# Mixing steps gathered in pairs, copies split by odd and even slot, and a float32 hash on four array tiles whose bits travel through DRAM

## The chip, the core and the metric

The kernel runs on one core of a Trainium2 chip. The core has five engines with instruction streams of their own: TensorE (PE, with its weight loads shown apart as PEld), VectorE (DVE), ScalarE (ACT), GpSimd (POOL) and SyncE (SP), which here issues the transfers. They meet through semaphores. TensorE writes to PSUM, which VectorE and ScalarE read; transfers go between DRAM and the on-chip memory (SBUF), or from SBUF to SBUF. The metric is the device time of one execution in microseconds (us).

## The reference

Three layers follow each other. The first is attention within hash buckets, over 2 x 8 heads of 768 tokens and 64 channels:

```python
q_bits = (np.einsum('bhsd,dk->bhsk', q, proj) > 0)
k_bits = (np.einsum('bhsd,dk->bhsk', k, proj) > 0)
mask = q_bucket[:, :, :, None] == k_bucket[:, :, None, :]   # a bucket is the number that 6 bits make
scores = np.where(mask, scale * np.matmul(q, k.transpose(0, 1, 3, 2)), -1000000000.0)
scores = scores - np.max(scores, axis=-1, keepdims=True)
attn = np.exp(scores)
attn = attn / (np.sum(attn, axis=-1, keepdims=True) + 1e-09)
return np.matmul(attn, v)
```

The second is a mixture of four experts, each a causal attention over 512 channels with its own projections; the two best experts of a token are weighed by a softmax of their gates. The third is a channel mix: each token is mixed with the one before it, goes through `relu(xk @ w_k)`, is squared and multiplied with `w_v`, and is gated by a sigmoid of `xr @ w_r`. All is float32.

## The kernel before

**Attention stage.** Two heads form a pair, and there are eight pairs. Step `p` of the program scores pair `p` and mixes pair `p - 1` (its probabilities times v). A step has 12 slots, six for each head: a slot scores one tile of 128 queries against all 768 keys. The text calls the six slots of one head a half. The first and the last steps stand by themselves, those between run in a loop of two steps. Every engine has its list of work by slot, written out as Python functions that emit instructions in program order; an engine never takes a later instruction first.

A slot on TensorE (`step` of the tensor block) is, before: a hash or a spreading of denominators (`sides`), the score tile (`score_tile`, L493 and L494: two products for each 384 keys), three transposes of the probabilities of two slots earlier (`turn` of half 0, L506), the mixing steps (`weigh`, L526), and three more transposes (`turn` of half 1). A mixing step takes one block of 128 keys; for it each of the pair's two heads has one float32 matmul whose result is 64 rows high, on its own part of the array. `weigh_at` says which steps a slot has: two in a head's first slot, one in each of the next four, none in the sixth.

A score tile goes to VectorE for its minimum (L635, with two small operations), then to ScalarE for the exponential (L571), then to TensorE for the transposes, and the transposed halves are copied out of PSUM by ScalarE (half 0 always, half 1 in every third slot, `turned_by_act`) or VectorE (the rest; L585 and L653). The exponential of slot s lets the scores and the transposes of slot s + 2 begin, since there are two buffers. Scores are computed from a rounded part and a rest of q and k: ScalarE makes the rounded part (L559), VectorE the rest (`lo`, L604).

The mask is added inside the score product: hash bits stand as extra rows in `qm` and `klm`, of which `qm` holds signs and `klm` large weights. The bits of the next head are computed during a head, one half of the tokens in slot 2 and the other in slot 3 (`hash_bits`, L465 to L467, three products each of rounded parts and rests), thresholded by VectorE (`keep_bits`, L611), and moved by SP.

SP issues all transfers in one order (`move`): four moves of operands within SBUF once the rest `lo` is done (L347 to L350), two of bits once they are thresholded (L352, L353), and, when the four have landed, the rest of q into the place of a moved part (`qhl<-lo`, L355). The first score of a head waits for all seven. Loads of the next q, k and v stand in the same order.

**Expert stage.** Steps `g` of 12 slots handle two experts each. The dictionary `WEIGH` names the mixing steps of each slot, (half of the queries, block of keys); a projection (`project`) fills a PSUM bank that ScalarE and VectorE empty (`e_kk`, `e_lo`) before the next one. Spare products fill slots of later steps. **Channel mix.** The change does not touch it.

## Time and profile before

| | us |
|---|---|
| median of 3 runs | 622.3 (621.46 to 622.39) |
| the profiled execution | 623.56 |
| its span, first to last instruction | 621.7 |
| TensorE busy | 571.0 (92%) |
| VectorE busy | 410.4 (66%) |
| ScalarE busy | 318.9 (51%) |
| GpSimd busy | 88.8 (14%) |
| mean granted TensorE clock | 0.983 of full speed |

Shares over the whole span mix three stages with different limits, so that a stage is read by itself: the attention stage runs to about 265 us, the expert stage to about 425, the channel mix to the end. In a row, "idle before" is time in which that engine stood still just before the instructions, and the arrow names what released it. Matmuls overlap in the array and their ends are modelled; the distance between the starts of two rows says more than the duration in either. A float32 matmul leaves two records.

### The profile page before, as it was taken

What the parts mean: (1) busy time and instruction counts of PE and PEld (TensorE: products, weight loads), DVE (VectorE), ACT (ScalarE), POOL (GpSimd) and SP (SyncE); (2) the same over time, 40 slices, a digit from 0 to 9 for tenths busy, and PEclk for the clock granted to TensorE, in tenths of its full rate; (3) what the DMA queues carried; (4) which work ended last, traced back from release to release, by engine and by line L of the source; (5) the groups of instructions that cost most, each with busy time, mean ns of one, the idle gap of its engine ahead of it and who ended that gap; (6) DMA issues with size and microseconds to landing.
All of it is one profiled execution on the core that took longest, in us unless ns stands there. A gap on an engine that the chain in (4) does not pass through costs nothing. (4 is left out here: it accounts for less than half of the span.)

```text
span 621.7 us, 9637 instructions
## 1 busy us (share of the span) xinstructions
PE 571.0 (92%) x3248; PEld 444.2 (71%) x3248; DVE 410.4 (66%) x796; ACT 318.9 (51%) x684; POOL 88.8 (14%) x97
## 2 busy tenths in 40 slices
PE   1979999999999999988989999977788989999997
PEld 1857676777677766577767878656676978988986
DVE  2797877787878788433454345546868897596472
ACT  2656777777776776434675534533652350340320
POOL 2060000000000011200050001012126340220000
PEclk9989999999999999989999999998989999999999
DMA  5554444343434453022322221100241100000001
GB/s 135 162 144 105 107 108 120 93 119 93 119 93 124 97 138 84 1 80 66 77 52 52 52 51 27 26 0 20 83 132 40 49 1 17 35 1 35 18 0 51
DMA packets 22161, 43.59 MB, mean 70 GB/s; under 512 B 3824, under 2 KB 7920, under 8 KB 22000
## 3 DMA queue, kind: packets, MB, share of 16 engines
q1 hardware_dynamic: 22128, 43.15, 26.6%
q8 instruction: 20, 0.33, 0.2%
q14 instruction: 13, 0.11, 0.1%
HBM read 16.79 MB, written 3.15 MB: 32 GB/s over the span
## 5 line engine op out<-in xcount | busy, mean ns | idle before, releaser
L571 ACT ACTIVATE prob<-score,sbias,ssc 128x768 f32<-128x768 f32 x96 | 95.5, 994 | 66.1 <-DVE sbias L638 41.0
L506 PEld LDWEIGHTS turned<-ident,prob 128*128 128x128 f32 x576 | 68.3, 142 | 50.6 <-issue 34.7
L635 DVE TENSOR_REDUCE smin<-score 128x1 f32<-128x768 f32 x96 | 91.3, 951 | 16.1 <-PE score L494 13.4
L506 PE MATMUL turned<-ident,prob 128*128 128x128 f32 x576 | 95.6, 282 | 3.1 <-DVE probT L653 2.4
L493 PE MATMUL score<-khh,qhl 128*128 128x384 f32 x192 | 71.8, 374 | 7.3 <-DMA qhl<-lo 6.1
L526 PE MATMUL mixed<-probT,v_nat 128*64 128x384 f32 x360 | 74.2, 507 | 0.0
L494 PE MATMUL score<-klm,qm 128*128 128x384 f32 x192 | 66.3, 345 | 0.0
L585 ACT COPY probT<-turned 128x384 f32<-128x384 f32 x128 | 59.2, 477 | 13.3 <-PE turned L506 12.2
L653 DVE COPY probT<-turned 128x384 f32<-128x384 f32 x64 | 35.6, 556 | 27.8 <-PE turned L506 27.8
L1398 PE MATMUL score<-m_h,wk_h 128*128 128x384 f32 x128 | 45.1, 353 | 8.5 <-DVE m_l L1516 4.5
L493 PEld LDWEIGHTS score<-khh,qhl 128*128 128x128 f32 x192 | 37.4, 195 | 9.6 <-issue 6.3
L1398 PE MATMUL score<-m_h,wk_l 128*128 128x384 f32 x128 | 44.2, 345 | 0.0
L1398 PE MATMUL score<-m_l,wk_h 128*128 128x384 f32 x128 | 44.1, 344 | 0.0
L1107 ACT ACTIVATE e_prob<-score,e_smin 128x128 f32<-128x128 f32 (+5 forms) x48 | 30.7, 640 | 26.0 <-PE turned L997 18.7
L419 POOL TENSOR_TENSOR rinv_w<-ones,rinv 128x384 f32<-128x384 f32 x16 | 13.3, 831 | 201.5 <-DVE rinv L620 201.5
L1189 DVE TENSOR_REDUCE e_smin<-score 128x1 f32<-128x128 f32 (+5 forms) x48 | 29.6, 619 | 17.7 <-PE score L985 17.7
L1539 DVE RECIPROCAL res<-res 128x512 f32<-128x512 f32 x12 | 40.2, 3353 | 0.4
L1367 POOL TENSOR_TENSOR now<-xT,mu 128x384 f32<-128x384 f32 x28 | 29.8, 1067 | 65.9 <-DVE both L1509 65.9
L1464 ACT ACTIVATE relu<-score 128x384 f32<-128x384 f32 x32 | 15.6, 488 | 43.5 <-PE score L1398 43.5
L494 PEld LDWEIGHTS score<-klm,qm 128*128 128x128 f32 x192 | 37.4, 195 | 0.0
L1398 PEld LDWEIGHTS score<-m_h,wk_h 128*128 128x128 f32 x128 | 24.8, 193 | 11.4 <-DVE wk_l L1498 5.3
L1467 ACT CAST sq_h<-sq 128x384 fp32r<-128x384 f32 x32 | 16.4, 514 | 31.2 <-DVE sq L1524 31.2
(166 smaller groups left out, 1228.5 us busy)
## 6 DMA issues: line engine op xcount, KB each, us to landing
khh<-qhl SPq DMA_DIRECT2D x32, 192.0 KB, 3.1
qk<-in_qT_dram SPq DMA_DIRECT2D x16, 192.0 KB, 3.2
qk<-in_kT_dram SPq DMA_DIRECT2D x16, 192.0 KB, 3.3
qm<-qhl SPq DMA_DIRECT2D x16, 192.0 KB, 3.5
klm<-lo SPq DMA_DIRECT2D x16, 192.0 KB, 3.7
qhl<-lo SPq DMA_DIRECT2D x16, 192.0 KB
v_nat<-in_v_dram SPq DMA_DIRECT2D x8, 384.0 KB, 3.3
out_dram<-res SPq DMA_DIRECT2D x12, 256.0 KB, 2.0
```

The lines of the kernel that those rows point to most:

```text
L493: pe.matmul(o, qhl[h][:, w], khh[h][:, cols(n)], start=True, stop=False)
L494: ins = pe.matmul(o, qm[h][:, w], klm[h][:, cols(n)], start=False, stop=True)
L506: ins = pe.transpose(turned[half][:, j * P:(j + 1) * P], prob[s % 2][:, half, j * P:(j + 1) * P], ident[:, :])
L526: ins = pe.matmul(mix_bank(p, half)[hh * D:(hh + 1) * D, 0:HALF], v_nat[pp][:, hh, j, :], probT[pp][hh][:, j, cols(half)], start=(j == 0), ...
L571: act.activation(prob[s % 2][:, :, :], score[s % 2][:, :, 0:HALF], ACT.Exp, bias=sbias[:, s % 2, :], scale=ssc[:, s % 2, :], accum_out=ssu ...
L585: act.copy(*turned_copy(p, s, half)).then_inc(probT_act, 1)
L635: dve.tensor_reduce(smin[:, b, :], score[b][:, :, 0:HALF], AX.XY, ALU.min).then_inc(min_ready, 1)
L653: dve.tensor_copy(*turned_copy(p, s, half)).then_inc(probT_dve, 1)
L1107: act.activation(e_prob[s % 2][:, 0:n], flat(s % 2)[:, 0:n], ACT.Exp, bias=e_smin[:, s % 2, :], scale=-1.0, accum_out=e_ssum[g % 2][:, h, ...
L1367: pool.tensor_tensor(now[k % 2][:, :], tokens(p, m, i), mu[:, m[1], m[2]:m[2] + 1].broadcast_to([P, HALF]), ALU.mult).then_inc(now_ready, 1)
L1398: ins = pe.matmul(o, a, b, start=(first and n == 3 * len(pairs) - 1), stop=(last and n == 0))
L1539: dve.reciprocal(res[:, t, :], res[:, t, :]).then_inc(sig_done, 1)
```

## The change

Four things change in the attention stage, and the first one also in the expert stage.

- **Gathered mixes.** A head's mixing steps stand two by two in its even slots (`weigh_at`), and both groups of transposes stand ahead of them. In the expert stage `WEIGH` puts them three by three in slots 2, 8 and 10, after all the transposes of the slot.
- **Odd-even copies.** ScalarE copies half 1 in odd slots, VectorE in even ones.
- **Float32 hash.** The hash reads q and k as loaded, in float32, with a matrix of 32 columns (24 of them in use: signs and their negatives for q and for k). The 768 tokens are cut into four quarters of 192, and each quarter's result lies in 32 rows of one PSUM bank. It stands in a head's first slot, ahead of the score. One VectorE operation thresholds all of it, with constants that VectorE sets at the start.
- **Bits by DRAM.** The quarters have to come next to each other in the rows of `qm` and `klm`. SP writes the 128 x 192 bits to a scratch in DRAM and reads 12 rows of four pieces for each of the two. In SP's order the wait for the bits and the write now stand ahead of the four moves, and the reads behind them.

On TensorE, from the end of slot 1 into slot 2 of a head in the loop, before (`turned` are the transposes, `mixed` the mixing steps, `side` the bank of the hash):

```order
L494 MATMUL score<-klm,qm 128x384
L297 REGISTER_ALU
L506 MATMUL turned<-ident,prob 128x128 x3
L526 MATMUL mixed<-probT,v_nat 64x384 x2
L299 REGISTER_ALU
L506 MATMUL turned<-ident,prob 128x128 x3
L461 REGISTER_ALU
L290 ISA
L465 MATMUL side<-qhl,hash_h 128x384
L466 MATMUL side<-qhl,hash_l 128x384
L467 MATMUL side<-lo,hash_h 128x384
```

The same engine after the change, the first slot of the second head of a step in the loop:

```order
L455 REGISTER_ALU
L458 MATMUL side<-qk,hash_f 32x192 x4
L480 REGISTER_ALU
L486 MATMUL score<-khh,qhl 128x384
L487 MATMUL score<-klm,qm 128x384
L486 MATMUL score<-khh,qhl 128x384
L487 MATMUL score<-klm,qm 128x384
L298 REGISTER_ALU
L499 MATMUL turned<-ident,prob 128x128 x3
L298 REGISTER_ALU
L499 MATMUL turned<-ident,prob 128x128 x3
L519 MATMUL mixed<-probT,v_nat 64x384 x4
```

The mixing steps no longer stand between two groups of transposes, two steps follow each other, and the hash has moved from slots 2 and 3 to the front of the first slot.

On SP, one head's transfers in the loop, before:

```order
L347 DMA khh<-qhl 64x768
L348 DMA khh<-qhl 64x768
L349 DMA qm<-qhl 64x768
L350 DMA klm<-lo 64x768
L351 REGISTER_ALU
L352 DMA qm<-bits 12x768
L353 DMA klm<-bits 12x768
L354 REGISTER_ALU
L355 DMA qhl<-lo 64x768
```

And after:

```order
L348 DMA bit_rows<-bits 128x192
L350 DMA khh<-qhl 64x768
L351 DMA khh<-qhl 64x768
L352 DMA qm<-qhl 64x768
L353 DMA klm<-lo 64x768
L354 REGISTER_ALU
L356 DMA qm<-bit_rows 12x4x192
L357 DMA klm<-bit_rows 12x4x192
L358 REGISTER_ALU
L359 DMA qhl<-lo 64x768
```

One transfer more stands first, and the two of bits read DRAM in place of SBUF.

On TensorE in the third of the expert stage's mixing steps of the program, slots 8 and 9, before (`e_qq` and `e_kk` are scores, `turned` transposes):

```order
L997 MATMUL turned<-ident,e_prob 128x128
L1020 MATMUL mixed<-e_pT,vg 64x384 x2
L982 MATMUL score<-e_kk,e_qq 128x512
L983 MATMUL score<-e_lo,e_qq 128x512
L985 MATMUL score<-later,identb 128x128
L997 MATMUL turned<-ident,e_prob 128x128 x2
L1020 MATMUL mixed<-e_pT,vg 64x384 x2
```

And after:

```order
L994 MATMUL turned<-ident,e_prob 128x128
L1017 MATMUL mixed<-e_pT,vg 64x384 x6
L979 MATMUL score<-e_kk,e_qq 128x512
L980 MATMUL score<-e_lo,e_qq 128x512
L982 MATMUL score<-later,identb 128x128
L994 MATMUL turned<-ident,e_prob 128x128 x2
```

Three blocks of keys are mixed in slot 8, none in slot 9.

The core of the diff:

```diff
-            hash_f = sb("hash_f", [P, P], F32)
-            hash_h = sb("hash_h", [P, P], F32R)
-            hash_l = sb("hash_l", [P, P], F32R)
+            hash_f = sb("hash_f", [P, QD], F32)
...
-            SPLIT_AT, BIT_AT = 0, (2, 3)
+            SPLIT_AT, BIT_AT = 0, 0
...
                 t = s % NT
-                return [0, 1] if t == 0 else [t + 1] if t < NT - 1 else []
+                return [t, t + 1] if t % 2 == 0 else []
 
             def turned_by_act(s, half):
-                return half == 0 or s % 3 == 2
+                return half == 0 or s % 2 == 1
...
+                    sp.wait_ge(bits_done, n_bit(p, h, i))
+                    sp.dma_start(bit_rows[n], bits_).then_inc(bits_out, 16)
                     sp.wait_ge(lo_done, n_split(p, h, i))
                     sp.dma_start(khh_[up], qhl_[low]).then_inc(operands_moved[n], 16)
                     sp.dma_start(khh_[low], qhl_[low]).then_inc(operands_moved[n], 16)
                     sp.dma_start(qm_[low], qhl_[up]).then_inc(operands_moved[n], 16)
                     sp.dma_start(klm_[low], lo_[low]).then_inc(operands_moved[n], 16)
-                    sp.wait_ge(bits_done, n_bit(p, (h, 1), i))
-                    sp.dma_start(qm_[bit], bits_[bit]).then_inc(bits_moved[n], 16)
-                    sp.dma_start(klm_[bit], bits_[32:32 + 2 * NB]).then_inc(bits_moved[n], 16)
+                    sp.wait_ge(bits_out, n_out(p, h, i))
+                    apart = bit_rows[n].rearrange("(c r) n -> r c n", r=QD)
+                    sp.dma_start(qm_[bit].rearrange("r (c n) -> r c n", c=NQ), apart[bit]).then_inc(bits_moved[n], 16)
+                    sp.dma_start(klm_[bit].rearrange("r (c n) -> r c n", c=NQ), apart[2 * NB:4 * NB]).then_inc(bits_moved[n], 16)
                     sp.wait_ge(operands_moved[n], n_moved[n](p, "kl", i))
...
+                def hash_bits(p, h, i):
+
+                    pe.wait_ge(qk_loaded[1 - h], qk_count(p, h, i))
+                    wait_side(pe, p, ("bit", h), i)
+                    for c in range(NQ):
+                        ins = pe.matmul(side[c * QD:(c + 1) * QD, 0:QW], hash_f[:, :], qk[1 - h][:, c * QW:(c + 1) * QW],
+                                        start=True, stop=True)
+                    ins.then_inc(side_filled, 1)
...
                         if turns(p, s):
                             turn(p, s, 0, i)
+                            turn(p, s, 1, i)
                         if mixes_in(p):
                             weigh(p, s, i)
-                        if turns(p, s):
-                            turn(p, s, 1, i)
...
+                def keep_bits(p, h, i):
+                    dve.wait_ge(side_filled, n_side(p, ("bit", h), i))
+                    if p >= 0:
+                        b = (p, 0) if h == 1 else (p - 1, 1)
+                        dve.wait_ge(bits_out, n_out(b[0], b[1], i))
+                    dve.tensor_scalar(bits[:, :], side[:, 0:QW], thr[:, :], bit_w[:, :],
...
+                dve.memset(thr[:, :], TINY).then_inc(bit_const, 1)
+                dve.memset(bit_w[:, :], BIG).then_inc(bit_const, 1)
+                dve.wait_ge(bit_const, 2)
+                for c in range(NQ):
+                    dve.memset(thr[c * QD:c * QD + 3 * NB, :], 0.0).then_inc(bit_const, 1)
+                    dve.memset(bit_w[c * QD:c * QD + 2 * NB, :], 1.0).then_inc(bit_const, 1)
+                dve.wait_ge(bit_const, 2 + 2 * NQ)
+                for c in range(NQ):
+                    dve.memset(thr[c * QD:c * QD + NB, :], TINY).then_inc(bit_const, 1)
                 dve.wait_ge(scale_ready, 2)
                 split_lo_part(-1, 1, 0)
                 dve.wait_ge(hash_loaded, 32)
-                dve.tensor_scalar(hash_f[0:D, 0:NB], hash_f[0:D, NB:2 * NB], -1.0, None, ALU.mult).then_inc(hash_neg, 1)
-                dve.tensor_scalar(hash_f[D:P, 32:32 + NB], hash_f[D:P, 32 + NB:32 + 2 * NB], -1.0, None,
-                                  ALU.mult).then_inc(hash_neg, 1)
-                dve.wait_ge(hash_neg, 2)
-                dve.tensor_copy(hash_h[:, :], hash_f[:, :]).then_inc(hash_hi, 1)
-                dve.wait_ge(hash_hi, 1)
-                dve.tensor_tensor(hash_l[:, :], hash_f[:, :], hash_h[:, :].bitcast(F32), ALU.subtract).then_inc(hash_ready, 1)
-                dve.wait_ge(const_ready, 4)
-                for n in range(2):
-                    keep_bits(-1, 1, n, 0)
+                dve.tensor_scalar(hash_f[0:D, NB:2 * NB], hash_f[0:D, 0:NB], -1.0, None, ALU.mult).then_inc(hash_ready, 1)
+                dve.tensor_scalar(hash_f[D:P, 2 * NB:3 * NB], hash_f[D:P, 3 * NB:4 * NB], -1.0, None,
+                                  ALU.mult).then_inc(hash_ready, 1)
+                dve.wait_ge(bit_const, 2 + 3 * NQ)
+                keep_bits(-1, 1, 0)
...
-            WEIGH = {0: [(0, 0)], 1: [(0, 1)], 2: [(0, 2)], 6: [(1, 0)], 7: [(1, 1)], 8: [(1, 2)], 9: [(1, 3)],
-                     10: [(1, 4), (1, 5)]}
+            WEIGH = {2: [(0, j) for j in range(HT)], 8: [(1, j) for j in range(HT)], 10: [(1, j) for j in range(HT, NT)]}
+            WEIGH_FIRST = {False: (2, 8), True: (0, 2)}
...
                             turn(g, s, 0)
+                        if (g, (s, 1)) in c_turn.place:
+                            turn(g, s, 1)
                         if g >= 1:
                             weigh(g, s)
                         if s in spares_of(g):
                             fill_spare(g, s, spares_of(g)[s])
-                        if (g, (s, 1)) in c_turn.place:
-                            turn(g, s, 1)
```

## Rows read from the trace of the kernel before

**Rows 1.** Busy us (instructions) of PE, PEld, DVE, ACT, POOL; PEclk; DMA; GB/s.

```profile
50.00:100.00 50.00, 50.00 (x313) 35.16 (x312) 39.97 (x95) 35.65 (x75) 3.33 (x4) 1.00 0.44 110
...
360.00:400.00 40.00, 39.70 (x258) 31.30 (x257) 20.64 (x53) 18.76 (x52) 1.62 (x2) 1.00 0.18 40
```

**Rows 2.** TensorE's order of time: start, length, line, operation, tiles, records [idle before].

```profile
106.03 0.44 PE L493 MATMUL score<-khh,qhl 128*128 128x384 f32 x1
...
107.26 1.51 PE L526 MATMUL mixed<-probT,v_nat 128*64 128x384 f32 x8
...
109.00 0.42 PE L493 MATMUL score<-khh,qhl 128*128 128x384 f32 x1
...
111.30 0.42 PE L465 MATMUL side<-qhl,hash_h 128*128 128x384 f32 x1
...
114.15 0.42 PE L465 MATMUL side<-qhl,hash_h 128*128 128x384 f32 x1
...
119.93 0.42 PE L493 MATMUL score<-khh,qhl 128*128 128x384 f32 x1
...
121.28 0.42 PE L493 MATMUL score<-khh,qhl 128*128 128x384 f32 x1
...
137.14 1.51 PE L526 MATMUL mixed<-probT,v_nat 128*64 128x384 f32 x8
```

**Rows 3.** Groups by line and shape: busy us, mean ns | idle before, releaser.

```profile
L571 ACT ACTIVATE prob<-score,sbias,ssc 128x768 f32<-128x768 f32 x96 | 95.5, 994 | 66.1 <-DVE sbias L638 41.0 <-PE turned L506 23.8
...
L526 PE MATMUL mixed<-probT,v_nat 128*64 128x384 f32 x360 | 74.2, 507 | 0.0
...
L585 ACT COPY probT<-turned 128x384 f32<-128x384 f32 x128 | 59.2, 477 | 13.3 <-PE turned L506 12.2
...
L611 DVE TENSOR_SCALAR bits<-side,thr,bit_w 44x384 fp32r<-44x384 f32 x31 | 20.6, 664 | 10.1 <-PE side L467 10.1
```

**Rows 4.** Order of time, VectorE and SP, the same half.

```profile
109.76 1.01 DVE L604 SCALAR_TENSOR_TENSOR lo<-qk,scale_qk,qhl 128x768 fp32r<-128x768 f32 x1
...
112.62 0.60 SPq L350 DMA_DIRECT2D klm<-lo  x1
...
117.42 0.52 SPq L355 DMA_DIRECT2D qhl<-lo  x1
```

**Rows 5.** Transfers: times issued, KB each, median us from issue to landing.

```profile
klm<-lo SPq DMA_DIRECT2D x16, 192.0 KB, 3.7
...
out_dram<-res SPq DMA_DIRECT2D x12, 256.0 KB, 2.0
```

**Rows 6.** Order of time, all engines, the start-up.

```profile
5.88 1.02 DVE L604 SCALAR_TENSOR_TENSOR lo<-qk,scale_qk,qhl 128x768 fp32r<-128x768 f32 x1 [4.76 <-ACT qhl L559]
...
8.80 0.60 SPq L350 DMA_DIRECT2D klm<-lo  x1
...
10.16 0.67 DVE L611 TENSOR_SCALAR bits<-mixed,thr,bit_w 44x384 fp32r<-44x384 f32 x1 [0.22 <-PE mixed L467]
...
12.58 0.52 SPq L355 DMA_DIRECT2D qhl<-lo  x1
...
15.38 0.66 PE L493 MATMUL score<-khh,qhl 128*128 128x384 f32 x1 [5.26 <-DMA qhl<-lo]
```

**Rows 7.** Order of time, VectorE and TensorE, the first pair's halves.

```profile
18.16 1.01 DVE L604 SCALAR_TENSOR_TENSOR lo<-qk,scale_qk,qhl 128x768 fp32r<-128x768 f32 x1
...
29.16 0.41 PE L493 MATMUL score<-khh,qhl 128*128 128x384 f32 x1 [0.39 <-DMA qhl<-lo]
...
46.06 0.43 PE L493 MATMUL score<-khh,qhl 128*128 128x384 f32 x1 [0.45 <-DMA qhl<-lo]
```

**Rows 8.** Order of time, VectorE and TensorE, the first expert step that mixes.

```profile
309.98 0.56 DVE L1175 TENSOR_TENSOR e_lo<-side,e_kk 128x384 fp32r<-128x384 f32 x1 [1.92 <-ACT e_kk L1085]
...
311.25 0.42 PE L933 MATMUL side<-x_h,wqk_h 128*128 128x384 f32 x1
...
318.57 0.55 PE L964 MATMUL side<-ident,e_rinv_w 128*128 128x128 f32 x3 [1.14 <-ACT e_rinv_b L1089]
```

More of the change, by code:

```diff
@@ L78, in lsh_moe_channel_mix @@
     SCALE = float(D) ** -0.5
-    assert D == 64 and S == 768 and PAIRS % 2 == 0 and (H // 2) == DC and 2 * NB <= 32 and E == 4
+    QD = 32
+    NQ = P // QD
+    QW = S // NQ
+    assert D == 64 and S == 768 and PAIRS % 2 == 0 and (H // 2) == DC and 4 * NB <= QD and E == 4
     with ExitStack() as whole:
@@ L150, in lsh_moe_channel_mix @@
             lo = sb("lo", [P, S], F32R)
-            bits = sb("bits", [P, S], F32R)
+            bits = sb("bits", [P, QW], F32R)
             scale_qk = sb("scale_qk", [P, 1], F32)
@@ L178, in lsh_moe_channel_mix @@
             const_ready = sem("const_ready")
+            bit_const = sem("bit_const")
             qm_zeroed = sem("qm_zeroed")
@@ L195, in lsh_moe_channel_mix @@
             bits_done = sem("bits_done")
+            bits_out = sem("bits_out")
             den_ready = sem("den_ready")
@@ L223, in mix_bank @@
                 return score[0][:, 0, :] if (p, half) == (PAIRS, 1) else mixed
-            def bit_bank(p, n):
-                return mixed if (p, n) == (-1, 1) else side
             def scores_in(p):
@@ L245, in sides @@
                 got = []
-                if prepares_in(p, h):
-                    got += [("bit", h, n) for n in range(2) if BIT_AT[n] == i]
+                if prepares_in(p, h) and i == BIT_AT:
+                    got += [("bit", h)]
                 return got + [("R", n) for n, u in enumerate(spread_at(p)) if u == s]
@@ L270, in lsh_moe_channel_mix @@
             n_split = per_step(lambda p: [h for h in range(2) if prepares_in(p, h)])
-            n_bit = per_step(lambda p: [(h, n) for h in range(2) if prepares_in(p, h) for n in range(2)])
+            n_bit = per_step(lambda p: [h for h in range(2) if prepares_in(p, h)])
             n_slot = per_step(lambda p: list(range(SLOTS)) if scores_in(p) else [])
@@ L280, in lsh_moe_channel_mix @@
                        for h in range(2)]
-            n_bits = [per_step(lambda p, h=h: ["q", "k", "ql"] if prepares_in(p, 1 - h) else [], by=16) for h in range(2)]
+            n_bits = [per_step(lambda p, h=h: ["q", "k", "ql"] if prepares_in(p, 1 - h) else [], by=16)
+                      for h in range(2)]
+            n_out = per_step(lambda p: [h for h in range(2) if prepares_in(p, h)], by=16)
+            bit_rows = [nc.dram_tensor(f"bit_rows{n}", [P, QW], F32, kind="Internal").ap() for n in range(2)]
             def wait_side(pe, p, c, i):
@@ L441, in step @@
                     if mixes_in(p):
-                        pool.wait_ge(side_filled, n_side(p - 1, ("bit", 1, 1) if p < PAIRS else ("R", 1), i))
+                        pool.wait_ge(side_filled, n_side(p - 1, ("bit", 1) if p < PAIRS else ("R", 1), i))
                         spread(p, 1, i)
@@ L458, in _ @@
             def _(pe):
-                def hash_bits(p, h, n, i):
-                    pe.wait_ge(lo_done, n_split(p, h, i))
-                    if bit_bank(p, n) is side:
-                        wait_side(pe, p, ("bit", h, n), i)
-                    o = bit_bank(p, n)[:, 0:HALF]
-                    pe.matmul(o, hash_h[:, :], qhl[1 - h][:, cols(n)], start=True, stop=False)
-                    pe.matmul(o, hash_l[:, :], qhl[1 - h][:, cols(n)], start=False, stop=False)
-                    pe.matmul(o, hash_h[:, :], lo[:, cols(n)], start=False, stop=True).then_inc(side_filled, 1)
+                def hash_bits(p, h, i):
[5 more added lines that the diff above has]
+                    ins.then_inc(side_filled, 1)
                 def spread_rinv(p, n, i):
@@ L519, in weigh @@
                     if s == NT:
-                        pe.wait_ge(probT_act, n_turn_by[True](p, (1, 0), i))
-                        pe.wait_ge(probT_dve, n_turn_by[False](p, (1, 1), i))
+                        pe.wait_ge(probT_act, n_turn_by[True](p, (1, 1), i))
+                        pe.wait_ge(probT_dve, n_turn_by[False](p, (0, 1), i))
                         if p < PAIRS:
@@ L606, in split_lo_part @@
                                              op1=ALU.subtract).then_inc(lo_done, 1)
-                def keep_bits(p, h, n, i):
-                    dve.wait_ge(side_filled, n_side(p, ("bit", h, n), i))
-                    r = slice(0, 32 + 2 * NB)
-                    dve.tensor_scalar(bits[r, cols(n)], bit_bank(p, n)[r, 0:HALF], thr[r, :], bit_w[r, :],
+                def keep_bits(p, h, i):
[4 more added lines that the diff above has]
+                    dve.tensor_scalar(bits[:, :], side[:, 0:QW], thr[:, :], bit_w[:, :],
                                       ALU.is_ge, ALU.mult).then_inc(bits_done, 1)
@@ L1008, in weigh @@
                             pe.wait_ge(y_stored, c_half(q, 1))
-                    if s == (2 if g == LAST else NT):
+                    if s == WEIGH_FIRST[g == LAST][1]:
                         pe.wait_ge(e_pT_act, c_turn_by[0](g, 1))
```

28 lines of the change are left out of this document (8 added, 20 removed).

## The prediction

> **What bounds the kernel now.** I read the busy time by stretch first: in the attention stage TensorE is busy 50.00 of 50 us at full clock, ScalarE 35.65 and VectorE 39.97, and late in the expert stage TensorE has 39.70 of 40 [rows 1]. Then TensorE's own order of time, because a pipelined engine can look busy while it waits. Work repeats by half (one head of six query tiles; I call one tile a slot). The half that starts at 106.03 ends at 121.28, 15.25 us; from its group of eight mixing records to the one two halves later it is 29.88 (107.26 to 137.14), so that the next half takes 14.63, and a mean one 14.94. The first of the two also spreads the denominators [rows 2]. The starts follow each other without a wait that the trace shows, so this stage is a sum of TensorE's instructions, and what is taken from them shortens it, until something else is late.
>
> The slots of this half give the prices [rows 2]. Slot 5 (scores and six transposes only) is 119.93 to 121.28 = 1.35 us. Slot 1, with one mixing step between its two groups of transposes, is 109.00 to 111.30 = 2.30, so that step costs 0.95. Slot 0 with two steps in one group is 2.97, so they cost 1.62. A further step in the same group is therefore 0.67, and opening and closing a group costs 0.28. Slot 2 is slot 1 with half a hash: 114.15 - 111.30 = 2.85, so half a hash is 0.55 and a head's hash 1.10.
>
> **The change part by part.** *Gathered mixes.* A half has five groups (2, 1, 1, 1, 1 steps) and gets three (2, 2, 2). Two groups fewer are 2 x 0.28 = 0.56 us per half. Pairs 1 to 7 score and mix in 14 halves: 14 x 0.56 = 7.8 us off. The last pair's mixing, without scores, has about one group fewer: 0.3.
>
> *Hash.* Six matmuls of 384 columns (1.10) go; four float32 matmuls of 192 columns, on four array tiles 32 columns wide, come. No row shows four tiles. The nearest is a mixing step: two float32 matmuls of 384 columns on two tiles; its records last 507 ns each and overlap to 74.2 us in all [rows 3], and the step costs 0.67. If tiles share time as freely by four, the new hash is half of that step's columns, 0.32, plus one group's 0.28, together 0.60. If only two tiles run together it is 0.92, if they go in turn 1.56; nothing suggests less than 0.5, since the group must be opened and closed. I take 0.60, nearest to the one row with tiles in it: 0.50 saved per head. Thirteen of the 14 halves prepare a head: 6.5 us off.
> The Trainium skill, "TensorE: Matmul & The Clock Gate", section "Measured speedup vs the span model", speaks for somewhat less: four row tiles gave 3.07 times, not four. By that the four matmuls would take 1.28 / 3.07 = 0.42, an estimate from that page, and the 6.5 would be 5.2; no run here shows it yet.
>
> *Copies.* ScalarE takes both halves' copies in odd slots, nine of a half's twelve instead of eight, 0.48 us more [rows 3]. ScalarE was busy 35.65 of 50 us, that is 10.7 of a mean half of 14.94; now 11.2 of about 13.9. VectorE loses a copy and, for bits, two operations of 0.66 against one over half the columns (about 0.4), so 12.0 falls to 10.5. Neither fills the half. Phase matters more: the exponential of slot s must end before the scores and transposes of slot s+2. An odd slot is now 1.35 us, an even one 2.97. Two slots give 4.3 us, and in them ScalarE has two exponentials and three copies, 2 x 0.99 + 3 x 0.48 = 3.4 [rows 3], and two short accumulator reads. It fits with about half a microsecond to spare; I price it at nothing, and if the slack is not there at 0.3 us per pair of slots, 0.9 per half.
>
> *Bits by DRAM.* SP now waits for the bits first, writes them to DRAM, then waits for the split, issues the four moves, waits for the write, issues two reads, and then waits for the moves before qhl<-lo. The split ends at 110.77, 4.74 us into the half; klm is issued at 112.62 [rows 4] and lands 3.7 later [rows 5]; qhl<-lo stood behind the bits until 117.42 and needs about 2.8 (from 12.58 to the score at 15.38 in the start-up [rows 6]). Without the bits in its way it can go at 110.77 + 1.85 + 3.7 = 116.3, 10.3 into the half, and land at 13.1. A half of 13.5 to 14.2 still covers that, and the next hash stands before the score that waits, 0.6 more. The DRAM write has from about 1.2 to 6.7 us into the half; a larger write to DRAM lands in 2.0 [rows 5]. So the detour costs nothing; the cover is one to two microseconds thick. Queued behind SP's new waits are only this half's moves and the next loads, which are needed a half later.
>
> *Start-up.* Before, the four moves followed the first split at once (split done 6.90, klm issued 8.80) and the bits came later, with qhl<-lo at 12.58 and the score at 15.38 [rows 6]. Now the moves stand behind the bits on SP. The bits' second copy ended at 10.83 (10.16 + 0.67); with a shorter hash and one copy I put it at 8.8, between 7.6 (split, signs, one copy) and 10.8. Plus one issue of 0.6, klm at 11.3, landing at 15.0, score at 17.8: 2.4 us lost, bounds 1.2 and 4.4. The first half ended on qhl<-lo, behind bits of slot 3 (15.38 to 29.16, 13.8 us). Its split ended 3.8 after its start (18.16 + 1.01) [rows 7]; plus 1.9, 3.7 and 2.8 the next half can start after 12.2: 1.6 won. The second (29.16 to 46.06) loses two bit copies and half its hash from its chain: 1.3 won, between nothing and 2.5. Together 0.5 won.
>
> *Expert stage.* Eight groups per step become three in three steps: 5 x 0.28 = 1.4 each. In the first of these steps two groups also covered the way of a projection through ScalarE and VectorE before the bank is free: one is subtracted until 309.98 + 0.56 = 310.54, and the next began at 311.25, with a mix of 0.8 between. Without that TensorE comes to it at 310.45 and waits some 0.2, twice, and a wait of 1.14 on ScalarE further on can take up what the first two groups save, 0.56 [rows 8]: 1.4 - 0.5 - 0.6 = 0.3 left. The other two steps have spare products as cover. 1.4 + 1.4 + 0.3 = 3.1 off.
>
> **Sum.** 7.8 + 0.3 + 6.5 + 0.5 + 3.1 = 18.2 us off the profiled span of 621.7, giving 603.5; 1.9 lies around the span (623.56 in all), so 605.4 for that execution. It was 1.26 above the median of the runs, 622.3, so against that 604.1; I say 604.0.
>
> **Rivals.** (1) *Tiles overlap less.* Two at a time: 13 x 0.32 = 4.2 back, 608; in turn, 13 x 0.96 = 12.5 back, 616.5. For it: no row shows four; against: two tiles share 74.2 us of busy time between records worth 182 [rows 3].
> (2) *ScalarE's odd slots become the wait.* Scores at even slots find the exponential late, 14 x 0.9 = 12.6 back, 617. For it: a slack of only half a microsecond; against: ScalarE's idle share, 14 of 50 us.
> (3) *SP's reads hold up qhl<-lo, and the kernel gets slower.* Each read has 48 pieces, and SP issues nothing else meanwhile. They delay qhl<-lo when they hold SP past 10.3 us into the half; with 2.8 to land, less the 0.6 of hash before the score, TensorE feels it from 11.7, and the half is longer than today's from 12.7. At 3.5 us each after 6.7 us, qhl<-lo goes at 13.7 and a half is 15.9 against 14.94, 14 x 0.96 = 13.4 slower, less the 3.1 of the expert stage: 632.6. Against it: 64-row transfers cost 0.5 to 0.6 to issue here [rows 4].
> (4) *TensorE's starts hide a loop through VectorE and ScalarE,* and the attention stage keeps its length: only 3.1 comes off, 619. Against it: slots differ by exactly what is put into them.
>
> **How the numbers follow.** The forecast (598 to 609) 0.68; two tiles at a time 0.08; in turn 0.03; ScalarE 0.09; the slower one 0.07; the hidden loop 0.05. The range 596.0 to 613.0 takes in the forecast, the two-tile case and the milder part of ScalarE's, about 0.8. Taking 0.2% (1.2 us) as what a measurement tells from no change: faster 0.88, within 0.04, slower 0.08.
>
> **What would show it.** Slot starts on TensorE: odd slots 1.35, even ones 2.97, the hash 0.6 with four records starting together, halves of 13.6 and 14.2. The first score at 17.8. No wait on qhl<-lo after pair 0. In the expert stage three groups per step. It is wrong if the hash's records start one after the other, if scores or transposes are released by ScalarE in even slots, or if a DMA releases the first score of every half.

## The result, and the profile after

The changed kernel takes 605.69 us (median of four runs, 604.62 to 607.62) against 622.15 before: a ratio of 0.9741, with a 95% interval of 0.9712 to 0.9769. I had said 604.0, within 596 to 613. Run once more beside other kernels it came to 0.9744 (0.9713 to 0.9775). The profiled execution took 604.62 with a span of 602.8, so 18.9 less span than before. The medians are only 16.5 apart: the profiled execution before (623.56) lies 1.4 us above its median, the one after 1.1 below. One execution of a later kernel (630.39 us, bits written three times) was slow as a whole and is left out of the medians below.

By stretch (the columns are those of [rows 1]; the first row lies in the attention stage, the second is pair 0's second half), the attention stage still has TensorE busy all the time. ScalarE has gone from 35.65 to about 40 of 50 us, VectorE from 39.97 to 38. The one bad stretch is the second half of pair 0, where TensorE is busy 12.09 of 17.60 us and its granted clock is 0.81:

```profile
50.00:100.00 50.00, 50.00 (x339) 35.95 (x336) 37.95 (x93) 40.00 (x83) 3.32 (x4) 1.00 0.49 120
...
30.20:47.80 17.60, 12.09 (x73) 10.00 (x69) 15.58 (x26) 10.57 (x23) 9.50 (x4) 0.81 0.61 186
```

TensorE's order of time in the half that answers to [rows 2]:

```profile
118.20 0.44 PE L486 MATMUL score<-khh,qhl 128*128 128x384 f32 x1
...
119.00 0.82 PE L499 MATMUL turned<-ident,prob 128*128 128x128 f32 x6
119.75 1.51 PE L519 MATMUL mixed<-probT,v_nat 128*64 128x384 f32 x8
121.19 0.44 PE L486 MATMUL score<-khh,qhl 128*128 128x384 f32 x1
...
122.57 0.42 PE L486 MATMUL score<-khh,qhl 128*128 128x384 f32 x1
...
125.55 0.44 PE L486 MATMUL score<-khh,qhl 128*128 128x384 f32 x1
...
129.91 0.44 PE L486 MATMUL score<-khh,qhl 128*128 128x384 f32 x1
...
131.47 0.53 PE L458 MATMUL side<-qk,hash_f 128*32 128x192 f32 x8
131.93 0.44 PE L486 MATMUL score<-khh,qhl 128*128 128x384 f32 x1
```

An even slot is 118.20 to 121.19 = 2.99, an odd one 121.19 to 122.57 = 1.38, and the hash 131.47 to 131.93 = 0.46. The hash's eight records start in two sets of four, all four of the first set between 131.46 and 131.49. The half is 13.73, and the one that also spreads the denominators 14.32. Before they were 14.63 and 15.25. From 62 to 245 us the trace names two waits of its matmuls, of 0.3 us each.

The start-up answers to [rows 6]. The bits now stand ahead of the moves on SP, and the first score is at 17.78 where I had 17.8:

```profile
5.82 1.02 DVE L595 SCALAR_TENSOR_TENSOR lo<-qk,scale_qk,qhl 128x768 fp32r<-128x768 f32 x1 [3.65 <-ACT qhl L550]
...
8.21 0.48 DVE L604 TENSOR_SCALAR bits<-side,thr,bit_w 128x192 fp32r<-128x192 f32 x1 [1.10 <-PE side L458]
8.77 0.35 SPq L348 DMA_DIRECT2D bit_rows<-bits  x1
...
11.00 0.60 SPq L353 DMA_DIRECT2D klm<-lo  x1
...
15.00 0.47 SPq L359 DMA_DIRECT2D qhl<-lo  x1
...
17.78 0.66 PE L486 MATMUL score<-khh,qhl 128*128 128x384 f32 x1 [8.08 <-DMA qhl<-lo]
```

SP in the steady half that starts at 118.20 answers to [rows 4]. The transfer qhl<-lo, the last that a half's first score needs, goes 9.5 us into the half (I had 10.3), and with the start-up's 2.8 to land it is there 1.4 us before the score at 131.93:

```profile
118.93 0.35 SPq L348 DMA_DIRECT2D bit_rows<-bits  x1
...
123.65 0.60 SPq L353 DMA_DIRECT2D klm<-lo  x1
...
127.69 0.47 SPq L359 DMA_DIRECT2D qhl<-lo  x1
```

Pair 0's second half answers to [rows 7], all engines in order of time. GpSimd's three instructions split the first expert weights (the middle one, of 1.89 us, is not shown). A VectorE instruction on 128x6 numbers takes 1.86 us and one on 128x1 takes 3.63, and each ends with the GpSimd instruction beside it (35.57 and 35.54; 42.11 and 42.10). TensorE waits behind them, 3.32 and 1.84 us, and its matmuls then run at a granted clock of 0.51, so that the slot from 43.28 to 45.79 takes 2.51 us:

```profile
33.23 2.31 POOL L427 TENSOR_TENSOR w_raw<-w_raw,minus_scale 128x1024 f32<-128x1024 f32 x1 [28.86 <-DMA w_raw<-in_w_qk_dram]
...
33.71 1.86 DVE L610 TENSOR_SCALAR rden<-ssum 128x6 f32<-128x6 f32 x1
...
37.58 4.52 POOL L432 TENSOR_TENSOR wqk_l<-w_raw,wqk_h 128x2048 fp32r<-128x2048 f32 x1
...
38.48 3.63 DVE L631 SCALAR_TENSOR_TENSOR sbias<-smin 128x1 f32<-128x1 f32 x1
...
38.68 0.52 PE L486 MATMUL score<-khh,qhl 128*128 128x384 f32 x1 [3.32 <-ACT prob L562]
...
42.63 0.90 PE L499 MATMUL turned<-ident,prob 128*128 128x128 f32 x3 [1.84 <-DVE probT L646]
43.28 0.69 PE L486 MATMUL score<-khh,qhl 128*128 128x384 f32 x1
...
45.79 0.42 PE L486 MATMUL score<-khh,qhl 128*128 128x384 f32 x1
```

The same half before shows the same three GpSimd instructions. TensorE waits 2.35 us behind the first two, and 0.98 behind the third, which holds the bias for 2.60; the slot behind that runs at full clock and takes 42.27 to 43.98 = 1.71:

```profile
36.54 4.54 POOL L438 TENSOR_TENSOR wqk_l<-w_raw,wqk_h 128x2048 fp32r<-128x2048 f32 x1
...
37.00 0.55 PE L506 MATMUL turned<-ident,prob 128*128 128x128 f32 x3 [2.35 <-DVE probT L653]
...
38.49 2.60 DVE L638 SCALAR_TENSOR_TENSOR sbias<-smin 128x1 f32<-128x1 f32 x1
...
42.27 0.45 PE L493 MATMUL score<-khh,qhl 128*128 128x384 f32 x1 [0.98 <-ACT prob L571]
...
43.98 0.44 PE L493 MATMUL score<-khh,qhl 128*128 128x384 f32 x1
```

In the first expert step that mixes [rows 8], the projection at 298.84 follows without a wait, one group of twelve records stands where three groups were, and the wait for ScalarE has shrunk from 1.14 to 0.36:

```profile
298.84 0.44 PE L930 MATMUL side<-x_h,wqk_h 128*128 128x384 f32 x1
...
302.75 1.52 PE L1017 MATMUL mixed<-e_pT,vg 128*64 128x384 f32 x12
...
305.87 0.55 PE L961 MATMUL side<-ident,e_rinv_w 128*128 128x128 f32 x3 [0.36 <-ACT e_rinv_b L1086]
```

The last stage is not touched, and is 2.2 us shorter. TensorE's granted clock differs in it. Two stretches before, 7.6 and 31.8 us behind the stage's start:

```profile
433.00:437.00 4.00, 4.00 (x15) 3.90 (x14) 2.08 (x5) 1.52 (x3) 0.00 (x0) 0.52 0.22 66
457.20:462.00 4.80, 4.79 (x14) 3.79 (x15) 0.98 (x2) 1.18 (x3) 1.27 (x1) 0.64 0.50 150
```

After, at the same distances:

```profile
416.30:420.30 4.00, 3.63 (x17) 3.17 (x15) 2.08 (x5) 1.86 (x4) 0.00 (x0) 0.81 0.22 66
440.50:445.30 4.80, 4.80 (x22) 3.85 (x22) 2.58 (x3) 2.13 (x4) 2.78 (x3) 1.00 0.42 143
```

The first fall, from 2.4 GHz to 1.2, is in both, only earlier after. The second is missing after, though TensorE had been as idle ahead of it (busy 2.31 of 4.2 us before, 2.30 of 4.2 after). The change does nothing to this stage's code, and the kernel before has executions of its own that are some 2 us shorter (last section), so that these 2.2 us are not shown to be its gain. The whole difference, by the profiled executions:

| stretch | before, us | after, us | won | forecast |
|---|---|---|---|---|
| to the first score | 15.38 | 17.78 | -2.40 | -2.4 |
| pair 0, two halves | 30.68 | 30.00 | 0.68 | 2.9 |
| pairs 1 to 7, to the first expert projection | 223.19 | 209.98 | 13.21 | 14.6 |
| expert stage, to its last output product | 156.16 | 150.99 | 5.17 | 3.1 |
| last stage | 196.25 | 194.09 | 2.16 | 0 |
| sum | 621.66 | 602.84 | 18.82 | 18.2 |

### The profile page after: what moved, and what is told of

It is laid out like the page before. It is cut to its first block and busy times, and to the rows that moved or that the text cites. A ratio compares the mean times of both kernels' runs of the same rounds, so it can differ in the third digit from the quotient of the medians.

```text
span 602.8 us, 9693 instructions
## 1 busy us (share of the span) xinstructions
PE 549.0 (91%) x3280; PEld 434.4 (72%) x3280; DVE 392.6 (65%) x776; ACT 325.7 (54%) x700; POOL 88.2 (15%) x92
## 5 line engine op out<-in xcount | busy, mean ns | idle before, releaser
L486 PE MATMUL score<-khh,qhl 128*128 128x384 f32 x192 | 76.1, 397 | 13.0 <-DMA qhl<-lo 8.1
L576 ACT COPY probT<-turned 128x384 f32<-128x384 f32 x144 | 63.9, 478 | 36.2 <-PE turned L499 36.2
L499 PE MATMUL turned<-ident,prob 128*128 128x128 f32 x576 | 80.9, 277 | 2.8 <-DVE probT L646 2.1
L499 PEld LDWEIGHTS turned<-ident,prob 128*128 128x128 f32 x576 | 70.1, 143 | 8.1 <-DVE probT L646 2.8
L519 PE MATMUL mixed<-probT,v_nat 128*64 128x384 f32 x360 | 67.8, 499 | 0.0
L519 PEld LDWEIGHTS mixed<-probT,v_nat 128*64 128x64 f32 x360 | 21.9, 136 | 23.8 <-issue 23.8
L1104 ACT ACTIVATE e_prob<-score,e_smin 128x128 f32<-128x128 f32 (+5 forms) x48 | 30.6, 637 | 10.3 <-DVE e_smin L1186 9.2
```

The source lines that it names most:

```text
L486: pe.matmul(o, qhl[h][:, w], khh[h][:, cols(n)], start=True, stop=False)
L499: ins = pe.transpose(turned[half][:, j * P:(j + 1) * P], prob[s % 2][:, half, j * P:(j + 1) * P], ident[:, :])
L519: ins = pe.matmul(mix_bank(p, half)[hh * D:(hh + 1) * D, 0:HALF], v_nat[pp][:, hh, j, :], probT[pp][hh][:, j, cols(half)], start=(j == 0), ...
L576: act.copy(*turned_copy(p, s, half)).then_inc(probT_act, 1)
L1104: act.activation(e_prob[s % 2][:, 0:n], flat(s % 2)[:, 0:n], ACT.Exp, bias=e_smin[:, s % 2, :], scale=-1.0, accum_out=e_ssum[g % 2][:, h, ...
```

## The experiments

Each ratio is to the kernel before as it ran beside that kernel, so that it cannot be formed from the medians in the text.

**Each part alone.** The first is the kernel before with all edits on mixes and copies, the second the changed kernel with these edits taken back, so that the hash is left.

> The kernel before, with the gathered mixes (attention and expert stage) and the odd-even copies, and the old hash. Theory (TensorE's instructions add up, nothing hides them): the slots of the two traces give 13.57 - 13.08 = 0.49 us per half for the groups, so a mean half of 14.94 becomes 14.45, an expert stage as long as in the changed kernel (151.0 instead of 156.2 us from its first projection to its last output product), and 622.2 - 14 x 0.49 - 0.4 - 5.2 = 609.7 us. Rival (the expert stage's 5.2 is not from the groups, and they give there the 3.1 that I had forecast): 153.1 us for that stage and 611.8. Rival (the groups only pay once the hash is out of slots 2 and 3, since two queues meet there): halves stay above 14.7 and the time above 613.

> The changed kernel with the mixes ungathered in both stages and the old copies, so that only the packed hash, its DRAM scratch and the new start-up are left. Theory: 0.46 us per half for 13 halves, first score at 17.8, pair 0 as in the changed kernel (0.7 won in both halves together), expert stage 156.2 as before: 622.2 + 2.4 - 0.7 - 13 x 0.46 = 617.9 us. Together with the run of the gathered mixes alone the two gains should add up to the 16.5 of the whole change. Rival (the packed hash pays less alone, because the halves then end on the transfers of the next head): halves of 14.7 and more, and 620 or above.

The mixes alone: 609.43 us, ratio 0.9772 (0.9734 to 0.981). Halves 14.73 and 14.13, that is 0.51 less than before in each; expert stage 151.18, last stage 194.08. The hash alone: 618.1, ratio 0.9916 (0.9891 to 0.9942). Halves 14.84 and 14.16 (0.41 and 0.48 less), first score at 17.71, expert stage 156.06, last stage 196.58. The theory holds by stretch: in the steady halves 0.51 and 0.45 add up to 0.96, where both together win 0.92, and the expert stage's 5 us belong to the groups alone. The profiled spans add up too (13.0 and 5.3 us, where the whole change won 18.9). The runs' times do so less well: 2.3% and 0.8% are 3.1%, where the whole change wins 2.6%, a difference for which the three intervals just leave room.

**The copies.** The changed kernel with the old split; the wait of slot 6 follows it.

```
-                return half == 0 or s % 2 == 1
+                return half == 0 or s % 3 == 2
```

> The changed kernel with the old split of the copies (ScalarE takes both halves in every third slot, not in every odd one). Theory (neither ScalarE nor VectorE ends a wait of the steady halves): the same time, 605.7 within 1 us, halves of 14.3 and 13.7. Rival (with both groups of transposes ahead of the mixes, a VectorE copy in an odd slot is late for the transposes of the next slot, by about 0.3 us in four slots of a half): 14 x 1.2 = 17 us slower, or some part of it, 608 to 623.

It took 611.8 us, 0.9831 (0.9796 to 0.9866). The halves are 14.63 and 14.35 instead of 14.32 and 13.73, and the mean 0.46 over 14 halves is 6.5 us: the rival is right, in one or two slots of a half. In order of time, an odd slot (to 125.50) and the next:

```profile
125.13 0.96 DVE L628 TENSOR_REDUCE smin<-score 128x1 f32<-128x768 f32 x1
...
126.26 0.55 DVE L646 COPY probT<-turned 128x384 f32<-128x384 f32 x1
126.29 1.12 PE L499 MATMUL turned<-ident,prob 128*128 128x128 f32 x6
...
126.86 0.31 PEld L499 LDWEIGHTS turned<-ident,prob 128*128 128x128 f32 x3 [0.32 <-DVE probT L646]
```

VectorE's copy stands behind the minimum of the same short slot, ends at 126.81, and the next slot's second transposes wait 0.32 for its bank. In the old order a mix stood ahead of these transposes and covered it: in the run of the hash alone, with the old order and the old split, weight loads wait up to 0.6 us for VectorE's copy between 62 and 245 us, but no matmul does. So odd-even copies are not a free extra: without them nearly all that the gathering wins in the attention stage (14 x 0.51 = 7.1) is lost again.

**The hash issued twice.**

```
-                    for c in range(NQ):
+                    for c in [*range(NQ), *range(NQ)]:
```

> The changed kernel with the hash's four matmuls issued twice over, the second time with the same values. Theory (four tiles share the time of one): a round more is two passes of 0.18 us per hash, 0.36, in 13 halves, and in the start-up: 605.7 + 14 x 0.36 = 610.7. Rival (two at a time): 0.72 each, 615.8. Rival (in turn): 1.44 each, 625.9.

```profile
122.17 0.86 PE L458 MATMUL side<-qk,hash_f 128*32 128x192 f32 x16
122.95 0.44 PE L486 MATMUL score<-khh,qhl 128*128 128x384 f32 x1
```

From 122.17 to 122.95 are 0.78 us against 0.46 in the changed kernel: four more matmuls cost 0.32, and the halves grow by 0.32 and 0.30. A further mixing step in a group, two matmuls of twice the columns on two tiles, costs 0.65 (three steps take 2.09 in the run of three steps below, two take 1.44); half the columns are 0.32, on two tiles or on four. So four tiles cost no more than two, where two at a time would have cost 0.64. The time was 612.0, 0.9821 (0.9782 to 0.9859), 1.3 above the theory; in its profiled execution pair 0 took 2.7 us more than the changed kernel's, and the expert stage 1.3.

**SP's order, and GpSimd's pieces.** One run moves the bits' wait and write behind klm; one cuts each instruction of the weights' split in eight; one does both. The core of the two edits:

```
-                    sp.wait_ge(bits_done, n_bit(p, h, i))
-                    sp.dma_start(bit_rows[n], bits_).then_inc(bits_out, 16)
                     sp.wait_ge(lo_done, n_split(p, h, i))
...
                     sp.dma_start(klm_[low], lo_[low]).then_inc(operands_moved[n], 16)
+                    sp.wait_ge(bits_done, n_bit(p, h, i))
+                    sp.dma_start(bit_rows[n], bits_).then_inc(bits_out, 16)
```
```
+                PIECES, CP = 8, DC * E // 8
...
+                        for k in range(PIECES):
+                            c = slice(k * CP * P, (k + 1) * CP * P)
+                            pool.tensor_copy(hi_[:, c], x[:, c]).then_inc(w_hi, 1)
```

> The changed kernel with SP's order turned: first the split and its four moves, then the bits' write to DRAM, its landing and the two reads. Theory (in the start-up the bits hold the moves back by the 1.9 us from the split's end at 6.84 to the write's issue at 8.77; in the steady halves the write then goes 4.7 us later, but its reads are still issued before the moves have landed, so qhl<-lo moves by half a microsecond at most and its cover of 1.4 us holds): first score at 15.8 instead of 17.8, halves of 14.3 and 13.7 as they are, 605.7 - 2.0 = 603.7 us. Rival (the later reads hold up qhl<-lo by the write's landing of 2.5 us, beyond the cover): halves longer by about 1 us, 605.7 - 2 + 13 = 617.

> The changed kernel with GpSimd's split of the first expert weights (three instructions of 2.3, 1.9 and 4.5 us in pair 0) cut into eight pieces each. Theory (in pair 0 VectorE's small instructions stand until the GpSimd instruction under way is done, 1.86, 0.77 and 3.63 us, and TensorE waits for ScalarE and VectorE behind that, 17.60 us for a half of 14.3): no VectorE wait above 0.7 us, the second half of pair 0 at about 15.0, 605.7 - 2.6 = 603.1 us. Rival (VectorE meets every piece, and the waits add up to the same): 17.6 and 605.7. Rival (the pieces' own cost makes GpSimd longer and the waits more): above 605.7.

> Moves first and the weights' split in pieces, together. Theory (different stretches, so they add up): 605.7 - 2.0 - 2.6 = 601.1 us. Rival (an earlier start only brings pair 0 sooner to the GpSimd split, whose load sets its time, so that the gain of the start-up is waited away): 603.

Moves first: 606.13 us, 0.9723 (0.9697 to 0.9749). The first score comes at 16.12, and the steady halves stay 14.3 and 13.7, with the write 5.4 us later in the half and qhl<-lo 0.7: the cover bears that for nothing. Yet the time is not shorter. In the profiled execution pair 0 took 31.06 instead of 30.00, with GpSimd's instructions in it as before. The expert stage took 152.57 instead of 150.99, with a granted clock of 0.62 from 400.0 to 404.5, where the changed kernel has 1.00 at the same distance from the stage's end. The last stage took 196.27, with the clock's second fall back:

```profile
441.00:445.50 4.50, 4.03 (x11) 3.19 (x12) 1.44 (x3) 1.03 (x2) 1.28 (x1) 0.62 0.48 126
```

Pieces: 599.96 us, 0.9627 (0.9602 to 0.9652), twice the gain that I expected. Pair 0's second half is 12.61 instead of 17.60, now at a granted clock of 1.00. GpSimd is slower in pieces (5.54 for what took 4.52), but no VectorE instruction waits more than half a microsecond:

```profile
33.89 0.37 DVE L623 TENSOR_SCALAR rden<-ssum 128x6 f32<-128x6 f32 x1
...
38.92 0.35 DVE L644 SCALAR_TENSOR_TENSOR sbias<-smin 128x1 f32<-128x1 f32 x1
...
39.69 5.54 POOL L440 TENSOR_TENSOR wqk_l<-w_raw,wqk_h 128x256 fp32r<-128x256 f32 x8
...
42.53 0.65 DVE L644 SCALAR_TENSOR_TENSOR sbias<-smin 128x1 f32<-128x1 f32 x1
```

The half has no mixes, so that even with waits of 1.31 and 0.61 on ScalarE it takes 12.6, not the 14.3 that I had reckoned with. Both together: 601.67, 0.9651 (0.9623 to 0.9679). The earlier start was lost again. Pair 0's second half now ended on qhl<-lo (a wait of 2.0), behind a write that landed 3.5 us after its issue, and the half after it took 15.96 instead of 14.32, at a granted clock of 0.89.

**Two groups of three steps.**

```
-                return [t, t + 1] if t % 2 == 0 else []
+                return [0, 1, 2] if t == 1 else [3, 4, 5] if t == 4 else []
...
-                return half == 0 or s % 2 == 1
+                return half == 0 or s % NT not in (1, 4)
```

> The changed kernel with two groups of three mixing steps per half (slots 1 and 4) instead of three groups of two, and VectorE's copies in the two long slots. Theory (a group costs TensorE 0.25 us and nothing else is late): 14 x 0.25 = 3.5 off, 602.2 us. Rival (two short slots of 1.38 us follow each other, and ScalarE, with an exponential of 0.99, its 0.2 and two copies of 0.48, 2.15 us a slot, is late for the scores two slots on; in the run with the old copies VectorE was late in the same way): 0.5 to 1.0 lost per short pair, 1 to 2 us per half, 615 to 630.

It took 616.27 us, 0.9896 (0.9865 to 0.9927): the rival's mechanism at the smaller size. Halves are 14.84 and 14.56, 0.5 and 0.8 longer than the changed kernel's. TensorE waits for ScalarE's copy ahead of the long slot and for its exponential behind the second short one:

```profile
121.19 0.93 PE L499 MATMUL turned<-ident,prob 128*128 128x128 f32 x6 [0.21 <-ACT probT L576]
122.04 2.16 PE L519 MATMUL mixed<-probT,v_nat 128*64 128x384 f32 x12
124.13 0.44 PE L486 MATMUL score<-khh,qhl 128*128 128x384 f32 x1
...
127.52 0.44 PE L486 MATMUL score<-khh,qhl 128*128 128x384 f32 x1 [0.41 <-ACT prob L562]
```

**A last version, and three controls.** The first has the moves ahead of the bits in the start-up alone (`if p < 0`), and the pieces; the second is the kernel before with the pieces; the third writes the bits three times:

```
+                    for again in (32, 16):
+                        sp.wait_ge(bits_out, n_out(p, h, i) - again)
+                        sp.dma_start(bit_rows[n], bits_).then_inc(bits_out, 16)
                     sp.wait_ge(bits_out, n_out(p, h, i))
```

> The changed kernel with the moves ahead of the bits in the start-up alone (later halves write the bits first, as in the changed kernel) and GpSimd's split in eight pieces. Theory (with the moves first in every half, a write that starts among the moves lands 3.3 to 3.5 us later, and pair 0's second half then ended on qhl<-lo; with the bits first it does not): first score at 16.2, pair 0 of 12.7 and 12.7, third half start at 41.6 instead of 43.0, and 600.0 - 1.4 = 598.6 us. Rival (the earlier pair 0 meets the weights' load and split at another place and waits there): 600 to 601.5. The time of the stages after the attention may differ by up to 3.5 us with the granted clock, as between the earlier runs, so that halves and stages are to be compared apart.

> The kernel before with GpSimd's split in eight pieces, and nothing else. Theory (the long GpSimd instructions held pair 0 of the kernel before as well, less, since its transposes and hash stood in the gap): second half of pair 0 from 16.9 to about 14, 622.2 - 2.9 = 619.3 us; the changed kernel with the same pieces (600.0) is then 19.3 below it, and the change by itself wins in pair 0 what I had forecast. Rival (in the kernel before the waits of that half are those of its own hash and bits, not GpSimd's): 16.9 and 622.

> The changed kernel with the bits written to DRAM three times, each write awaited, before they are read back. Theory (the detour is hidden only as long as qhl<-lo leaves about 10.3 us into the half; two more writes of 2.5 to 3.3 us after klm's issue put it at 12.6 to 13.2, and it needs 2.8): the first score of each half waits for qhl<-lo 1.5 to 3 us, 13 halves, and 3 more in the start-up: 605.7 + 3 + 13 x 2.2 = 637, between 628 and 648. Rival (the cover is thicker than the 1.4 us that I read): halves unchanged, 609.

> The changed kernel itself once more, beside the others on one chip. Theory (the 2.2 us that its unchanged last stage was shorter than before are the granted clock, which falls at set places of this kernel's own sequence): last stage 194.1 us again, with full clock some 31 to 36 us behind its start, ratio 0.974 to before. Rival (they are chance, different in each execution): the stage anywhere between 194.0 and 196.6, the ratio up to 0.978.

The last version: 599.04 us, 0.9635 (0.9612 to 0.9658). Pair 0 is 12.35 and 12.99, and the third half starts at 41.35 where the pieces alone had 42.97. In the runs' times this 1.6 does not show: the intervals of the two overlap. Both are faster than the changed kernel.

Before with pieces: 618.81, 0.9947 (0.9928 to 0.9965), with pair 0's second half at 13.20 instead of 16.90. So GpSimd held the old kernel too, 3.7 us against 5.0 in the changed one. Free of that, the change wins 13.20 - 12.61 = 0.6 in that half (0.2 against the last version's 12.99); with the long instructions it lost 0.7. The first half of pair 0 took 12.10 here instead of 13.78, in code that the pieces do not touch.

Bits three times: 622.70, 1.0037 (1.0005 to 1.007). I expected 637, and the mechanism is right at about half the size (17.0 slower than the changed kernel instead of 31). SP in a half that starts at 113.39, and TensorE at its end:

```profile
118.84 0.60 SPq L353 DMA_DIRECT2D klm<-lo  x1
119.57 3.49 SPq L356 DMA_DIRECT2D bit_rows<-bits  x2
...
125.22 0.47 SPq L362 DMA_DIRECT2D qhl<-lo  x1
```
```profile
128.02 0.44 PE L489 MATMUL score<-khh,qhl 128*128 128x384 f32 x1 [0.24 <-DMA qhl<-lo]
```

qhl<-lo leaves 11.8 us into the half and lands 2.8 later, and this loop makes the halves of the later pairs about 14.6, 0.3 or 0.9 longer. The two writes cost less than I took (klm's issue to qhl<-lo is 6.4 us; it is 4.0 in the changed kernel). A detour 2.3 us longer that makes the shorter half 0.9 longer fits the cover of 1.4 us read above.

The changed kernel again: 606.56. Its last stage took 194.17, so that both profiles of this kernel lack the clock's second fall. Its executions still differ, 603.24 to 608.69. In the profiled one pair 0's second half took 18.80 against 17.60, at a granted clock of 0.73 against 0.81, and the expert stage 152.34, of which 1.2 is one wait for a transfer.

## Why the prediction was right

The large terms came out by the mechanism that the sum names, at somewhat other sizes. That the total came so close was partly luck, since misses of 1 to 2 us in the single terms cancelled.

*Gathered mixes*: right, and the size 0.51 a half instead of 0.56. The traces also show what a group's 0.28 is made of: two steps take 1.44, so opening a group is 1.44 - 2 x 0.65 = 0.14, and the rest lay in the transposes. In an odd slot of the changed kernel six transposes run from 122.00 into the next score at 122.57, 0.57; in the kernel before, three and three around a mix, they took 0.42 and 0.31 (125.01 to 125.43, 126.22 to 126.53).

*Hash*: the slot that ends in it takes 129.91 to 131.93 = 2.02 against 1.38, 0.64 where I had 0.60 (0.46 its own, the rest in transposes that no longer run into a score); 0.41 to 0.48 saved instead of 0.50. (The sum took 0.32 for half of 0.67, which is 0.335; that changes little.) Rival 1 is out: the four records start together, and the repeated hash shows 0.32 for four. By the Trainium skill, "TensorE: Matmul & The Clock Gate", section "Measured speedup vs the span model" (3.07 times for four row tiles), a round would have been 0.42, an estimate from that page; the measurement shows no such loss for these four column tiles.

*Copies*: priced at nothing, which came out, so that rival 2 is out, but the reasoning had a hole. I asked whether ScalarE could bear more, and not what VectorE's copies would do if nothing was changed. The run with the old split shows that the edit carries about 6 us.

*Bits by DRAM*: right, free, with a cover of 1.4 us. Rival 3's loop exists, as the run with three writes shows, at a detour that is 2.3 us longer. Rival 4 is out, since both parts shorten every half.

*Start-up*: -2.4 to the tenth for the first score. Pair 0's first half came to 12.40 where the chain of moves had given 12.2, so that 1.38 was won for the forecast's 1.6. But that is no sure gain of the change: the kernel before with pieces has the same code there, and took 12.10 in its profile.

The step that failed is the one behind it: "The second (29.16 to 46.06) loses two bit copies and half its hash from its chain: 1.3 won". It lost 0.7. That half was not bound by this chain but by GpSimd's three instructions, which held VectorE's sum and biases, and with them the exponential and TensorE. SP issues the weights' transfer right behind the qhl<-lo on which the half's first score waits, so that GpSimd starts 3.1 us into the half and ends 11.9 into it, before and after alike. The score behind the long bias comes 13.1 us into the half in both (42.27 - 29.16 and 43.28 - 30.18). What the change took away ahead of it was hidden behind that wait, and the wait stayed. The slot that follows ran at full clock before (1.71) and at a granted clock of 0.51 after (2.51): these 0.8 us are the loss. I had read only the wait at the half's end, 0.45 on qhl<-lo [rows 7], and not those inside it.

*Expert stage*: 3.1 was too little. The three steps with mixes won 1.19, 1.70 and 2.02, where I had 0.3, 1.4 and 1.4, and 0.26 lies ahead of them. The loss that I took off in the first of them did not come: the two groups that had covered a projection's way were not needed for it, and the wait on ScalarE shrank with the rest. That the stage's gain comes from the groups is shown by the run of the mixes alone (151.18); why the other two steps won more than 1.4 was not settled.

*The last stage* was not in the sum. Its 2.2 us of clock, the expert stage's 2.1 and the attention stage's misses (-1.4 in pairs 1 to 7, -2.2 in pair 0) nearly cancel: 18.8 for 18.2. The single terms were worse than the sum, and by the medians 16.5 were won.

## What to carry to other kernels

When work is taken from a busy engine, look for waits inside the stretch, not only at its end: a wait whose end another engine sets eats what is won in front of it. Before counting on a gathered order, ask of each copy whose bank it frees what stood between it and the next writer; moving that away can cost as much as the gathering gives. Long instructions of a side engine are to be cut where another engine's short ones meet them: eight pieces won 5.7 us here, a third of what the whole change won, although GpSimd took longer.

## What the runs showed of the hardware

VectorE stood until the GpSimd instruction beside it ended: 3.63 us for a bias on 128x1 that takes 0.15 otherwise. This hit the bias and the 128x6 sum, and not the minimum, which reads PSUM (0.94 at 37.43, beside the same GpSimd instruction), nor the 128x1 scale (0.15 at 38.41). The Trainium skill, "SBUF — State Buffer", section "Who interferes with whom", says that a VectorE instruction with two SBUF inputs contends with a GpSimd instruction that reads SBUF, and calls the port pair that the two engines share an exclusive lock; the bias has two such inputs, and the trace agrees. The 128x6 sum has one, and why it stood too is not settled here.

TensorE's clock makes a stage's length jump without an edit to it: the last stage took 196.3 to 196.6 us in four profiles (before, the hash alone, before with pieces, moves first) and 194.0 to 194.8 in the other ten. In the two of the first kind shown above, the granted clock falls a second time, to 0.64 and 0.62, some 32 us into the stage. All three profiles with the old expert order have this second fall, and one of eleven with the new, but the order is not shown to be the cause. The two kinds differ in when the first fall comes: from 3.7 to 4.4 us behind the stage's start the granted clock is still 1.00 in the four profiles that have the second fall, and 0.50 in the ten that do not. The kernel before itself runs in two ways: of its 46 executions beside the experiments 25 took 620.3 to 622.9 us at a mean granted clock of 0.983 to 0.989, and 21 took 623.7 to 625.0 at 0.980 to 0.983, as the profiled one did but for 0.2 us (623.56 at 0.983). They left no traces, so that it is not shown that this fall parts them. What sets the first fall's place was not settled.

In the start-up, too, the same score products, which later start 0.18 us apart, started 0.32 apart until 23.8 us in the kernel before and until 19.3 in the same kernel with pieces, and pair 0's first half took 13.78 and 12.10. The granted clock reads 1.00 in both there, so that the clock is not shown to be the cause.
